# Three buffer slots instead of four for the retention inputs, weight slabs asked for earlier, decay tables on another queue

**Trace summary.** How to read it: one execution, slowest core, us unless ns; L and a number is a source line. 1 busy time by engine, 2 the same in 40 slices (tenths; PEclk the granted TensorE clock), 3 DMA queues, 4 the chain that set the end, 5 groups by cost and what they waited for, 6 DMA issues and landing times.

```text
span 924.3 us, 13671 instructions
## 1 busy us (share of the span) xinstructions
PE 913.4 (99%) x5832; PEld 879.4 (95%) x5832; DVE 357.6 (39%) x646; ACT 299.4 (32%) x559; POOL 36.6 (4%) x54
## 2 busy tenths in 40 slices
PE   7999999999999999999999999999999999999998
PEld 6999999999999999999999999999999999999997
DVE  4776754354453454365753131131122113113112
ACT  1236654343343343355542121121121112112111
POOL 4640000000000000000000000000000000000000
PEclk9999999999999999999999999999999999999999
DMA  9994000000000000003430010001001001001001
GB/s 353 322 367 193 1 1 1 1 1 2 1 1 1 1 1 1 1 4 133 137 103 1 1 35 1 1 1 35 1 1 35 1 0 35 1 1 35 1 1 35
DMA packets 20061, 42.57 MB, mean 46 GB/s; under 512 B 1568, under 2 KB 12320, under 8 KB 20000
## 3 DMA queue, kind: packets, MB, share of 16 engines
q1 hardware_dynamic: 19856, 41.50, 12.8%
q10 hardware_dynamic: 144, 0.20, 0.1%
HBM read 36.97 MB, written 4.72 MB: 45 GB/s over the span
## 4 chain that ended last, share of the span: by engine, by line
PE 97%; DMA 1%; SPq 1%; DVE 0%; POOL 0%; ACT 0%; issue 0%; POOLq 0%
PE score_b L380 5%; PE score_a L380 5%; PE score_a L378 5%; PE score_b L378 5%; PE score_b L379 5%; PE score_a L379 5%; PE score_a L326 4%; PE score_a L327 4%; PE ret_b L344 4%; PE kv_b L344 4%; PE score_b L327 4%; PE score_a L328 4%; PE ret_b L345 4%; PE kv_b L345 4%; PE score_b L328 4%; PE kv_b L399 4%
## 5 line engine op out<-in xcount | busy, mean ns | idle before, releaser
L494 DVE TENSOR_TENSOR gate_w<-relu_s,relu_r 128x384 f32<-128x384 f32 x96 | 53.6, 559 | 126.9 <-ACT relu_r L606 126.8
L380 PE MATMUL score_a<-xh,w_all 128*128 128x384 f32 x288 | 96.7, 336 | 0.0
L380 PE MATMUL score_b<-xh,w_all 128*128 128x384 f32 x288 | 96.7, 336 | 0.0
L378 PE MATMUL score_a<-xh,w_all 128*128 128x384 f32 x288 | 96.6, 335 | 0.0
L378 PE MATMUL score_b<-xh,w_all 128*128 128x384 f32 x288 | 96.6, 335 | 0.0
L379 PE MATMUL score_a<-xl,w_all 128*128 128x384 f32 x288 | 96.5, 335 | 0.0
L379 PE MATMUL score_b<-xl,w_all 128*128 128x384 f32 x288 | 96.5, 335 | 0.0
L615 ACT ACTIVATE gh<-gated 128x384 fp32r<-128x384 f32 x96 | 50.4, 525 | 115.8 <-DVE gated L497 115.8
L523 DVE TENSOR_TENSOR gated<-score_a,relu_s 128x384 f32<-128x384 f32 x36 | 20.1, 558 | 155.6 <-ACT relu_s L635 155.6
L503 DVE TENSOR_TENSOR gl<-gated,gh 128x384 fp32r<-128x384 f32 x96 | 53.6, 558 | 55.0 <-ACT gh L615 55.0
L635 ACT ACTIVATE relu_s<-score_a 128x384 f32<-128x384 f32 x36 | 17.7, 492 | 160.3 <-PE score_a L380 160.3
(11 more groups left out here) (107 smaller groups left out, 2047.7 us busy)
## 6 DMA issues: line engine op xcount, KB each, us to landing
kq<-k_q SPq DMA_DIRECT2D x16, 576.0 KB, 6.3
w_raw<-w SPq DMA_DIRECT2D x12, 768.0 KB, 4.4
kvt<-kv_tok SPq DMA_DIRECT2D x16, 512.0 KB, 5.4
w1a_raw<-w SPq DMA_DIRECT2D x12, 512.0 KB, 9.3
out<-x_all SPq DMA_DIRECT2D x18, 256.0 KB, 2.8
w1b_raw<-w SPq DMA_DIRECT2D x4, 512.0 KB, 6.8
decays<-decays_c SPq DMA_DIRECT2D x3, 193.5 KB, 6.1
vtail<-v_tail SPq DMA_DIRECT2D x16, 32.0 KB, 5.1
```

The costliest lines, as they stand in the source:

```text
L378: pe.matmul(o, w2_slab(f, 0)[:, at], xh[:, k, :], start=(k == 0), stop=False)
L380: mm = pe.matmul(o, w2_slab(f, 1)[:, at], xh[:, k, :], start=False, stop=(k == KT - 1))
L494: nc.vector.tensor_tensor(gate_w[:, :], relu_s[:, :], relu_r[:, :], ALU.add).then_inc(gatew_ready, 1)
```

**Timings so far.**

| what | value |
|---|---|
| median of 3 runs | 926.25 us (926.05 to 927.11) |
| profiled execution, its own time | 926.05 us |
| its span | 924.3 us |
| TensorE matmul busy | 913.4 us, 99% |
| VectorE busy | 357.6 us, 39% |
| ScalarE busy | 299.4 us, 32% |
| GpSimd busy | 36.6 us, 4% |
| DMA packets | 42.57 MB, mean 46 GB/s |

**Task.**

```python
scores = scale * np.matmul(q, k.transpose(0, 1, 3, 2))      # q, k, v: 4 x 8 heads x 576 x 64
gamma = 1.0 - 2.0 ** (-5.0 - np.arange(H))
Dmat = np.where(rel >= 0, gamma[:, None, None] ** rel[None, :, :], 0.0)
ret = np.matmul(scores * Dmat, v)                            # retention
x = ret.transpose(0, 2, 1, 3).reshape(B * S, H * D)          # 2304 x 512
h = x @ w_in                                                 # 512 -> 2048
g = np.where(h >= 1, h, np.where(h <= -1, 0, (h + 1) ** 2 / 4))
x = g @ w_out                                                # 2048 -> 512
out = ((x @ w_a) * (x @ w_b)) @ w_out2                       # 512 -> 1536 -> 512
```

**Modification.** The inputs of the retention get three slots instead of four. The decay tables of the four head pairs (193.5 KB each) are all asked for at the start on ScalarE's queue; before, three of them stood in SyncE's queue between the first units. The first weight slab is asked for after unit 9 instead of unit 12, the second and third after units 11 and 13 instead of after the last unit.

```diff
-SLOTS = 4
+SLOTS = 3
...
             for n in range(UNITS):
                 load_unit(n)
-                if n < PAIRS - 1:
-                    sp.dma_start(decays[:, n + 1, :], decays_c[:, n + 1, :]).then_inc(decays_loaded[n + 1], 16)
-                if n == 12:
-                    load_w1(0)
-            for f in range(1, W1A):
+                if n in (9, 11, 13):
+                    load_w1((n - 9) // 2)
+            for f in range(EARLY, W1A):
                 load_w1(f)
...
-            act.dma_start(decays[:, 0, :], decays_c[:, 0, :]).then_inc(decays_loaded[0], 16)
+            for p in range(PAIRS):
+                act.dma_start(decays[:, p, :], decays_c[:, p, :]).then_inc(decays_loaded[p], 16)
```

**Predicted.** TensorE was taken to bound the retention stage, the first 71 us, with nothing to spare. 926.25 + 1 (quiet units) + 3.9 (slabs) + 0.3 (start) = 931.4, lowered to 930.9 us for shorter landings; range 928.2 to 933.5.

**After the run.** Slower: a run takes 0.69% more time than it did.

The changed kernel takes 933.07 us (median of 4, 931.71 to 933.32), the kernel before beside it 926.15 us (925.86 to 927.11). The ratio is 1.0069, 95% interval 1.0057 to 1.0082: 0.7% slower, clear of the noise. All 21 executions of the changed kernel on record took 931.28 to 935.36 us, with a median of 932.82; the profiled one took 932.44 us. Its span is 930.6 us, 6.3 us longer than that of the kernel before.

A forecast was written before the change was run, and what follows sets the result against it.

The forecast's parts named there:

- The quiet units: Retention-stage units without a slab's delay: three slots cost 0.08 us a unit, about 1 us over twelve.
- The slabs: Weight slabs after units 9, 11 and 13 delay landings: up to 1.9 us each, taken as 1.3, together 3.9 us.
- The early slabs help only ScalarE, which TensorE doesn't wait for: Retention stage: the weight slabs' earlier arrival helps only ScalarE; no time was credited for it.
- The start: Four decay tables beside the first unit delay it; the third unit's transfer gives most back, leaving 0.3 us.
- about 1 us: Start of the kernel: delay of the first unit by four decay tables loaded beside it, before anything is given back.
- shorter landings: Retention stage: the longer period per unit shortens the landing, taking the forecast from 931.4 to 930.9 us.

**Why the forecast held, and which of its terms were wrong.**

**The main cause is the lost slot.** With the whole change but four slots the kernel took 927.51 us, against 926.09 before and 933.07 for the change as it is; with three slots and nothing else it took 931.50 us. The forecast of 930.9 us, in a range of 928.2 to 933.5, named this mechanism: with three slots a unit's `kvt` (its keys and values) is asked for so late that only 4.54 us are left for it to land before GpSimd must decay the keys and TensorE wants them. The changed kernel's landings from 38 us on were 4.5 to 6.8 us, and from 25 us on TensorE waited for decayed keys six times, where the kernel before never did. With the whole change but four slots the landings were as long, 6.0 to 6.9 us from 36 us on, and no such wait came: the fourth slot adds a unit of 3.72 us to the room. When the keys alone were asked for about 2.2 us earlier, with slots and total bytes unchanged, the median fell to 930.15 us (928.77 to 933.50); the intervals of the two ratios still overlap, but TensorE's waits from 20 to 75 us fell from 3.8 to 1.7 us.

**The quiet units** were put at 0.08 us each, 1 us for twelve. Measured: 0.36 us from unit 3 to unit 8, and 0.36 us more at unit 9, whose `kvt` was asked for before the first slab. Landings of units 4 to 8 were 4.2 to 4.8 us; an explanation that was only argued is that the queue is emptier when it is asked later, as the forecast had it.

**The slabs** were put at 1.3 us each, 3.9 us. Measured in the changed kernel's trace: 3.06 us from unit 8 to unit 12, 1.01 us in the rest of the stage; without unit 9's 0.36 us that is 3.7 us. Part of it is a wait that the forecast didn't have: the keys and queries of unit 10, right behind the first slab, landed 7.7 us after their issue and cost 0.65 us.

The size fits this kernel, but the reason was too narrow, and that is where the forecast was lucky. By its own terms three slots with a single slab between the units would cost 1 + 1.3 = 2.3 us; with three slots alone, which is that kernel, it measured 5.4 us by the median. And with the three slabs moved to the very start the time did not fall (933.08 us): unit 3 began 1.84 us later still, and later a landing of 6.7 us with no slab near it made TensorE wait 2.01 us. What three slots lack is room for any late landing. What made that one late stays open.

**"The early slabs help only ScalarE, which TensorE doesn't wait for"** was true of four slots and false of three. With three slots and the slabs where they were before, ScalarE waited 5.4 us for the second slab, its copy of the retention's result stood behind that wait, and TensorE waited 1.8 us for the copy; that kernel took 933.54 us. It was the same with three slots and nothing else changed. So the earlier slabs don't explain the loss: moving them back didn't bring the time down, with the tables on either queue (933.07 against 933.54 us, 931.65 against 931.50 us).

**The start was the term that was mis-sized**: 0.3 us forecast, 1.96 us in the profiled execution up to unit 3. The four decay tables share the DMA engines with the first units, and these are full then (a busy share of 0.96 or more in every microsecond from 5 to 14). In the changed kernel GpSimd gets the first `kvt` at 7.27 us and the second at 11.30 us:

```profile
7.27 1.04 POOL L236 TENSOR_TENSOR kvt<-kvt,decays 128x512 f32<-128x512 f32 x1 [6.41 <-DMA kvt<-kv_tok]
...
11.30 1.06 POOL L236 TENSOR_TENSOR kvt<-kvt,decays 128x512 f32<-128x512 f32 x1 [1.75 <-DMA kvt<-kv_tok]
```

Before, these were 6.62 and 10.05 us. So far the forecast's "about 1 us" was right. The Trainium skill ("DMA: Bandwidth & Descriptors", Queues, rings and completion order) says that each DMA engine takes packets in turn from the queue rows that have work for it; the later first units agree with that. What was missed is that TensorE was not yet at its full pace. In the changed kernel the first inner product took 1.92 us, in the kernel before 1.04 us:

```profile
12.41 1.12 PE L275 MATMUL kv_b<-kvt 128*64 128x64 f32 x16 [0.36 <-POOL kvt L236]
13.32 1.92 PE L292 MATMUL ret_b<-probs,kvt 128*64 128x128 f32 x16
```

The kernel before reached the fast pace at about 10 us, this execution at about 15 us. The slower pace costs about 0.9 us on that product, 0.4 us on the key-values before it (1.12 instead of 0.69) and some tenths on the rest, and unit 3, which waited 0.74 us for its keys before, could hide only that much. How long it lasts varies, and not by the tables alone: with the same tables and three slots but the slabs late, the fast pace came at about 13 us and unit 3 began only 0.6 us later than before; with three slots alone, the tables as before, it came at about 14 us, and unit 3 began 0.5 us later. So the 1.96 us are those of one execution. What the tables cost is better read from the medians, though each of these is of four to ten executions that spread over 1 to 4 us: 1.4 us with three slots and early slabs (933.07 against 931.65), 2.0 us with three slots and late slabs (933.54 against 931.50), and with four slots the tables and the early slabs together cost 1.4 us (927.51 against 926.09).

**The clock takes its share of the later waits in some executions.** With three slots alone, a wait of 2.3 us was followed by a granted clock of 0.50, that is 1.2 GHz, for about 3 us; the unit behind the wait took 5.04 us instead of 3.72, so the clock took 1.32 us. Two more profiled executions show it, each at 0.50 for two to three us and a unit of 5.32 us, 1.60 us lost: with three slots and the slabs late, behind waits of 0.93 and 1.13 us, and with three slots and the tables as before, behind waits of 0.19 and 1.65 us. The changed kernel's own profile doesn't show it behind 0.65 and 1.00 us, nor does the one with the slabs at the start behind 2.01 us; what decides isn't shown. The Trainium skill ("TensorE: Matmul & The Clock Gate", The HAM clock gate) says that the gate passes four or eight of every eight pulses of a 2.4 GHz clock, after how busy TensorE has been; the 0.50 in the windows and the inner product's 1.92 against 1.04 us agree. A sum of waits alone is therefore low for such a kernel.

**The number.** The forecast's terms come to 4.7 us, the profiled execution lost 6.4 us. The start is 1.7 us above its term, and the 0.5 us that the forecast took off for shorter landings stands against 0.3 us less in the quiet units and 0.2 us less at the slabs, so these nearly cancel. The median of the changed kernel, 933.07 us, is 0.6 us above the profiled execution; that isn't resolved.

**What to carry to other kernels.**

Before a buffer is taken from a ring, work out the room that is left: from the moment that the last reader of the slot is done to the moment that the next reader wants the data, less every step between landing and use. Compare it with the longest landing in the trace, not with the median; here 4.54 us stood against a median of 4.7 us in the quiet stretch and of 6.4 us behind a slab in the kernel before, and the changed kernel then had landings up to 6.8 us. And when a tight consumer starts to stall, look again at waits that were harmless on other engines, since work that TensorE needs may stand behind them: here a wait of ScalarE's for a weight slab cost TensorE 1.8 us.

**What the runs showed that was not expected.**

Behind the start, landings of the same 512 KB ranged from 3.4 us (after the queue had run empty) to 6.8 us in the changed kernel's profiled execution, and up to 8.0 us with three slots alone. The granted clock in the view of windows reads 1.00 from 12 to 15 us, where matmuls took nearly twice their usual time; only their durations tell of the slow start, while the dip to 0.50 after a wait later on is shown there.
